# Attention into SoLU: the first tile's square root placed ahead of the last x copies on ScalarE, the third tile's x split placed earlier

## What was changed

On ACT, the third tile's x_hi moves from behind the last x copies into the first lag step (g = G), between the last two `weighted_out`. The first tile's root moves from the very end to directly behind the first tile's exponential, ahead of the two last x copies; a one-column Sqrt on a scratch tile is put in front of it, so that the Sqrt table is asked for there. On POOL, the third tile's x_lo moves ahead of the last head's normalisation.

```diff
-        exp_table = sb("exp_table", [32, 2], F32)
+        exp_table = sb("exp_table", [32, 3], F32)
...
             for i in range(2):
                 start.cut_x_low(pool, i, i)
+            start.cut_x_low(pool, 2, 0)
             normalise(HEADS - 1)
-            start.cut_x_low(pool, 2, 0)
...
                     if g == G - 3:
                         for i in range(2):
                             start.cut_x_high(act, i, i)
+                if g == G:
+                    start.cut_x_high(act, 2, 0)
             act.wait_ge(dense_step, dense_steps(PIECES))
             start.exps(act, 0, 0, first_e)
+            nc.scalar.activation(exp_table[:, 2:3], mask_scale[32:64, 0:1], ACT.Sqrt)
+            start.square_root(act, 0)
             for i in range(2):
                 x_out(HEADS // 2 - 1, i)
-            start.cut_x_high(act, 2, 0)
-            start.square_root(act, 0)
```

## The computation

```python
# clustered attention, 2 x 8 heads of 768 x 64: softmax over the keys of the query's own cluster
attn = softmax(where(same_cluster, q @ k.T / 8, -1e9)) @ v
x = attn.transpose(0, 2, 1, 3).reshape(1536, 512)
# SoLU layer, 512 -> 1024 -> 512
h = x @ w_in
solu = h * softmax(h)
ln = (solu - mean(solu)) / sqrt(var(solu) + 1e-6) * g_ln
x = ln @ w_out
# top-1 mixture of 8 experts, 512 -> 1024 -> 512, capacity 384 tokens each
```

## Where the time went without the edit

| what | value |
|---|---|
| median of 3 runs | 706.84 us (705.65 to 707.66) |
| profiled execution | 708.04 us, of which 706.3 us are the span from first to last instruction |
| busy share of the span | PE 90%, PEld 81%, DVE 60%, ACT 57%, POOL 42% |
| mean granted clock of PE | 0.962 of 2.4 GHz |
| attention, then SoLU | to about 296 us, then to about 456 us |

### Its profile

The page is one execution under the profiler, slowest core; times in us unless marked ns, Lnnn a source line. Parts: engine busy times, 40 slices in busy tenths (PEclk is TensorE's granted clock), DMA queues, the critical chain, the costliest instruction groups (busy, mean ns, idle before and its releaser), DMA issues. The chain is left out here.

```text
span 706.3 us, 12871 instructions
## 1 busy us (share of the span) xinstructions
PE 635.6 (90%) x4596; PEld 571.8 (81%) x4596; DVE 426.8 (60%) x786; ACT 402.8 (57%) x767; POOL 294.4 (42%) x277
## 2 busy tenths in 40 slices
PE   2999999999999999699999998617998999999993
PEld 1999999999999998588888887516897988887982
DVE  4688888888888885376565464153564426545620
ACT  3588888888988886444645543203544335544520
POOL 4357676568787864295320100011223041241221
PEclk9999999999999999899999999756999999999998
DMA  5666555655546410181200000027666155666210
GB/s 147 158 166 165 137 147 125 159 146 126 143 117 162 117 43 1 31 313 45 78 26 15 31 16 15 30 76 263 206 207 212 63 195 195 235 209 210 99 36 12
DMA packets 37381, 86.11 MB, mean 122 GB/s; under 512 B 6720, under 2 KB 8896, under 8 KB 37315
## 3 DMA queue, kind: packets, MB, share of 16 engines
q1 hardware_dynamic: 33474, 75.78, 37.0%
q0 software_dynamic: 3840, 9.45, 3.8%
HBM read 53.74 MB, written 12.58 MB: 94 GB/s over the span
## 5 line engine op out<-in xcount | busy, mean ns | idle before, releaser
L567 DVE TENSOR_TENSOR p_lo<-lnt_ps,p_hi 128x384 f16<-128x384 f32 x192 | 104.9, 549 | 25.1 <-ACT p_hi L435 25.1
L435 ACT ACTIVATE p_hi<-lnt_ps 128x384 f16<-128x384 f32 x192 | 91.5, 488 | 37.5 <-PE lnt_ps L686 36.9
L562 DVE TENSOR_REDUCE neg_max<-h_ps 128x1 f32<-128x768 f32 x96 | 91.6, 954 | 25.1 <-PE h_ps L675 24.6
L686 PE MATMUL lnt_ps<-consts,p_exp 128*128 128x128 f32 x576 | 94.1, 279 | 2.6 <-DVE p_lo L567 2.4
L675 PE MATMUL h_ps<-KK,QQ 128*128 128x384 f32 x384 | 92.7, 364 | 3.9 <-DMA KK<-mask_rows 3.9
L1273 POOL DMA_INDIRECT out<-x_t,info x24 | 24.3, 1011 | 160.3 <-ACT x_t L1282 124.5
L698 PE MATMUL one_ps<-v_cut,p_hi 128*128 128x192 bf16 x576 | 90.0, 246 | 0.7 <-ACT pv_sb L435 0.7
L459 ACT ACTIVATE p_exp<-h_ps,neg_max 128x768 f32<-128x768 f32 x96 | 86.7, 903 | 5.6 <-DVE neg_max L562 5.6
L699 PE MATMUL one_ps<-v_cut,p_lo 128*128 128x128 bf16 x576 | 87.4, 219 | 0.0
L686 PEld LDWEIGHTS lnt_ps<-consts,p_exp 128*128 128x128 f32 x576 | 70.5, 145 | 11.9 <-issue 6.1
L675 PEld LDWEIGHTS h_ps<-KK,QQ 128*128 128x128 f32 x384 | 64.0, 194 | 4.1 <-issue 4.1
(11 more groups left out here) (226 smaller groups left out, 1691.0 us busy)
## 6 DMA issues: line engine op xcount, KB each, us to landing
w_raw<-in_w SPq DMA_DIRECT2D x40, 512.0 KB, 4.1
x_t<-in_w SPq DMA_DIRECT2D x24, 512.0 KB, 3.7
QQ<-qk_hi SPq DMA_DIRECT2D x32, 192.0 KB, 3.2
KK<-qk_hi SPq DMA_DIRECT2D x32, 192.0 KB, 3.7
qk<-in_qT SPq DMA_DIRECT2D x16, 192.0 KB, 3.7
qk<-in_kT SPq DMA_DIRECT2D x16, 192.0 KB, 4.0
v_raw<-in_v SPq DMA_DIRECT2D x16, 192.0 KB, 2.7
QQ<-qk_lo SPq DMA_DIRECT2D x16, 192.0 KB, 4.2
```

The source lines that it names most:

```text
L435: return nc.scalar.activation(out, in_, ACT.Copy, **kw)
L562: V.tensor_reduce(neg_max[:, g % PB:g % PB + 1], both(s_ps[g % 2]), AX.XY, ALU.max, negate=True).then_inc(max_done, 1)
L567: V.tensor_tensor(p_lo[g % PB][:, TH * i:TH * (i + 1), :], t_ps[i][:, 0:HALF].rearrange("p (k q) -> p k q", q=P), p_hi[g % PB][:, TH * i:T ...
L686: ins = nc.tensor.transpose(t_ps[i][:, P * k:P * (k + 1)], p_exp[g % PX][:, P * kt:P * (kt + 1)], ident)
```

## Expected

PE's L129 waited 4.5 us at the attention-SoLU seam for ACT's root, 4.3 us late by queue order. Sum: 5.13 + 0.69 - 0.15 = 5.67 us, from the median 706.84 to 701.2 us; range 699.4 to 703.8.

## On the chip

The kernel now needs 0.76% less time.

Five runs with the change had a median of 701.44 us (699.35 to 703.39), five of the kernel before 707.19 us; the ratio is 0.9924, 95% interval 0.9897 to 0.9950. So the change took 5.75 us or 0.8% off. The forecast was 701.2 us, 5.67 less. A repetition later, beside other runs of the kernel before, gave 701.35 against 706.23, ratio 0.9927 (0.9911 to 0.9944).

The account below looks back on a forecast made before the run.

Parts of the forecast that it names:

- seam term: Between attention and SoLU: PE starts the next block at 291.64 instead of 296.77, 5.13 us gained.
- x_hi at no cost: On ACT: the third tile's x_hi, 0.62 us, fits in a 1.17 us idle gap between pv_sb copies; cost 0.
- x_lo ahead of the normalisation: On POOL: the last head's normalisation slips 0.4 us, with 1.5 us of cover left before PE wants x_rows; cost 0.
- The preload at no gain: On ACT: the table load doesn't wait for the root's semaphore, so the tiny Sqrt gains 0; at most 1.28 us otherwise.
- The root, the x copies at their old times, two paths meeting at L129: At the seam: root 287.96, x copies unmoved; L109 ends 289.92, x transposes 289.91, so L129 starts at 290.07.
- Clock up: At the seam: PE stays at the high clock; L129 takes 1.03 us, next block's first eight matmuls 2.09 instead of 3.75.
- The rival with the falling clock: At the seam: PE's clock falls all the same, giving 701.7 us, or 702.5 if down before L129; chance 0.20.
- Second and fourth tile: 0.69 kept of 1.66, 0.15 lost to x_lo, 0.54 net: In SoLU: of 1.66 us from the clock, DVE's second-tile L109 leaves 0.69; POOL's fourth-tile x_lo costs about 0.15.
- a freed L109: Rival, second tile: POOL's hold on DVE vanishes, L109 1.79 us earlier, x_lo sets PE; 6.3 us gained, 700.5; chance 0.05.
- One sign of being wrong: From SoLU to the experts: the lead of 5.7 us shrinking or growing before the experts begin would show the prediction wrong.

Follow-up runs that it names:

- the root alone: The kernel before with only the root and its tiny Sqrt ahead of the x copies, third tile's split unmoved: 702.17 against 706.65 us, ratio 0.9935.
- before, transposes in the wait: The kernel before plus 40 transposes with unused result in PE's wait between the last x transposes and L129: 704.51 against 707.36 us, ratio 0.9969.
- no preload: The full change without the tiny Sqrt: 701.59 us against 706.65 for the kernel before, ratio 0.9926.
- before, products in the wait: The kernel before plus 18 ordinary matmuls with unused result in PE's wait between the last x transposes and L129: 702.34 against 707.36 us, ratio 0.9935.
- the change again: The full change unaltered, in other runs beside the kernel before: 701.35 against 706.23 us, ratio 0.9927.
- x_lo early: The full change with POOL's x_lo of the fourth tile behind SoLU's first weight cast: 699.33 us against 706.65 for the kernel before, ratio 0.9890.
- the split alone: The kernel before with only the third tile's x_hi and x_lo moved ahead, root last, no preload: 706.27 against 706.65 us, ratio 0.9991.
- the last waits filled: The kernel before plus ten ordinary matmuls with unused result in each of SoLU's two last tiles: 702.60 against 706.23 us, ratio 0.9943.

## Afterwards

### Why the prediction was right, and which of its terms was off

The mechanism was the one forecast: ACT's queue order, not ACT's work, held the root. Its seam term was 5.13 us; the traces have 5.12. Step by step:

- *x_hi at no cost.* Right: the pause went from 1.17 to 0.65 us and nothing behind it moved.
- *x_lo ahead of the normalisation.* Right, cost 0; the slip was 0.26 rather than 0.4 us, since ACT could start x_hi before the pv_sb copy had fully ended.
- *The preload at no gain.* Right, shown by the run without it.
- *The root, the x copies at their old times, two paths meeting at L129.* Right: root 4.76 us behind the exponential, L129 directly behind the x transposes.
- *Clock up.* Right in all six profiled executions that have the seam in full. The rival with the falling clock (0.20) needed a longer pause: in the run with the root alone, 1.67 us more behind the same 14 transposes was enough. Its support from the Trainium skill's statement that transposes don't count lost much with the run of transposes in the wait. That run has them densely packed; whether sparse ones count for less is not shown.
- *Second and fourth tile: 0.69 kept of 1.66, 0.15 lost to x_lo, 0.54 net.* This is the term that was mis-sized. Measured from the next block to the third L129: 26.16 before, 25.99, 25.94 and, without preload, 25.51 after, so 0.17, 0.22 and 0.65. I moved DVE's and POOL's chains by exactly the block's shift. They hang on the weights' landing as well, which isn't fixed: the first cast began 4.55 us after PE's first matmul before, 4.44, 4.91 and 4.48 after. In the first profile the second cast waited for data besides, L109 then took 1.13 us rather than 2.60, and PE lost at x_lo (1.31) what it had gained at L109. In the repetition it was the other way round (1.18 at L109). I had listed a freed L109 as a rival of 0.05 with x_lo next in line; x_lo came next, and later than assumed.

Four kernels have POOL's order of before, the clock up at the seam, and PE waiting for DVE's L109 at the second L129. In them the term follows the first cast almost exactly:

| kernel | first cast after PE's first matmul | gained to the third L129 |
|---|---|---|
| before, transposes in the wait | 4.00 | 1.10 |
| no preload | 4.48 | 0.65 |
| before, products in the wait | 4.74 | 0.39 |
| the change again | 4.91 | 0.22 |

Each row adds up to 5.10 to 5.13; at the 4.55 of before it would be some 0.57, and the forecast was 0.54. In these four and in before, L109 of the second tile ends 7.52 to 7.55 us after the first cast begins. So the working of the term was right, and what failed was that it took the landing of the weights as fixed.

The seam and this term are 5.3 us in the two profiles of the change; the medians moved by 5.75 and 4.88. That the first came within 0.1 us of the forecast 5.67 is luck. The accuracy of the medians is set by things that I had left out: SoLU's end, where the same pauses cost 0 to 4.3 us by the clock, and the experts, where the last column of the table differs by 2.2 us. One sign of being wrong that I had named did come: the lead at the start of routing wasn't 5.7 us but, counted from the exponential, 9.6 and 8.1 in the two profiles, and at the third L129 5.3 instead of 5.6 to 5.8. What came on top behind the third L129 is the clock at SoLU's end. Two kernels with the full seam (no preload, x_lo early) have 134.5 and 134.7 us there, about as long as before, so it doesn't come with the change each time.

One thing stays open. Twice the time of a run, times what its mean granted clock lacks to 1, is its time at the low clock. In the repetition the 11 runs of before have 52.4 us of it on average, less the seam's 6.8 us 45.6; the 11 runs of the change have 44.2, those without preload 46.7, with x_lo early 45.0, with transposes in the wait 45.0, and the four with ordinary matmuls in the wait 38. The three profiles with a low clock at the seam and no filling behind it (before, the split alone, the root alone) have a stretch to routing of 134.7 to 134.8 us; of the six without it, two have 134.5 and 134.7 and four have less. That may be chance, or a clock that stayed up at the seam may make a later fall rarer. By these averages, 1.4 us less at half the clock, it is under a microsecond of the change's gain, and no run here tells the two apart; the run with the last waits filled shows only what the falls cost.

### What to carry to other kernels

An engine that is idle in one place and late in another may only have its queue in the wrong order: look for the instruction that someone waits for, ask when its inputs were ready (here 4.3 us earlier), and put in front of it only what is ready later still. When the late step moves, find the engine that ends the block next; here POOL's x_lo would have taken back 1.2 of 5.1 us. Where another engine's chain hangs on a DMA, don't carry its time over with the shift: look at how the landing scatters (4.00 to 4.91 us here). And price a wait of PE with the clock that it costs afterwards: filling two waits of 2.6 us with useless matmuls gained 3.6 us in the median.

### What the hardware showed that I had not expected

- Transposes alone, 54 of them from 287.90 to 295.04 us, held TensorE at 2.4 GHz in the execution that was profiled.
- Pauses far shorter than the 4.5 us of the old seam can lower the clock: 1.67 us behind 14 transposes and a pause of 0.58 once, 2.6 us in some executions and not in others. The same instructions took 130.6, 132.1 or 134.8 us for that reason.
- An activation table load runs ahead of the semaphore wait of the instruction that it is for. The prediction had read this from the earlier trace rows; the run without the preload bears it out. The next activation followed the load's end at once (284.31 + 1.28, then the tiny Sqrt at 285.61).
- DVE's L109, the same operation on the same size, took 0.81 us when POOL was idle and 1.09 to 2.60 us while POOL was at work beside it.
